# Strassen expert stage: weight renewal, GpSimd sums and input loads placed at other points

### Which function is being tuned?

```python
# q, k, v: (4, 8, 768, 48); beta: (4, 8, 768)
for t in range(S):                                   # S = 768
    y[:, :, t] = einsum('bhd,bhde->bhe', q[:, :, t], state)
    v_old = einsum('bhde,bhd->bhe', state, kt)       # kt: normalised key, vt: value
    state = state + bt * einsum('bhd,bhe->bhde', kt, vt - v_old)
x = y as (3072, 384)
p = domain_probs / (domain_probs.sum(-1) + 1e-09)    # (3072, 4)
for e in range(4):                                   # w1 (4, 384, 1024), w2 (4, 1024, 384)
    h = maximum(x @ w1[e], 0)
    out += p[:, e:e + 1] * (h @ w2[e])
return (sigmoid(out @ w_gate) * (out @ w_val)) @ w_out   # w_gate, w_val (384, 1536), w_out (1536, 384)
```

### Which lines change?

- In the attention stage the last layer of the half expert (`down`) waits for three of four low parts before its first products of tile 0, and for all four before its last ones; the end of the stage no longer waits for the stores of `part`, the next stage's loads of `acc` do.
- In the chunks, the inputs of chunk 1 are loaded ahead of `acc`, and `acc` chunks 2 to 5 behind the first weight of expert 1. The eight renewals of expert 1, which came in fours behind chunks 1 and 3, now come one by one inside chunks 3 to 5 (`FIRST`). GpSimd does the totals of block 1 ahead of all renewals.
- Input blocks 0 to 2 of the groups are loaded in chunk 5, and the blocks 3 to 11 ahead of the weights of expert 2 instead of behind them. The last `down` of chunk 5 comes behind the first product of group 0, and the product `S1 T1` of group 0 behind `S2 T2`.
- In the groups, `renew1` of group g is done in group g + 1 and `renew2` in group g + 2, each between two of the group's own copies. GpSimd makes the sums of the next renewal (`add`) before it waits for ScalarE's copy of the second weight (`low2`). The second half of the second weight is loaded one group later.

```diff
@@ -141,7 +141,7 @@
         hl_done = sem("hl_done")
         dn_rdy = sem("dn_rdy")
         part_done = sem("part_done")
-        part_stored = [sem(f"part_stored{i}") for i in range(2)]
+        part_stored = early.stored
 
         consts_in = sem("consts_in")
         beta_in = sem("beta_in")
@@ -463,7 +463,6 @@
                         store_part(m, o)
                 for o in range(2):
                     sp.wait_ge(y_out[o], 64 * NW)
-                    sp.wait_ge(part_stored[o], 16 * NW)
 
             @block.gpsimd
             def _(pool):
@@ -965,6 +964,8 @@
                         t, f = f, part
                         tile = slice(P * t, P * (t + 1))
                         if f == 0:
+                            pe.wait_ge(hl_done, KH * m + KH - 1 + t)
+                        if f == KH - 1:
                             pe.wait_ge(hl_done, KH * (m + 1))
                         for a, b in ((0, 1), (1, 0), (0, 0)):
                             last = mm(ebank[t][:, 0:KD * P], hs[a][:, f, tile], w2h[b][:, f, :],
@@ -987,6 +988,7 @@
         self.w1, self.w2 = w1[0].rearrange("(t p) f -> p t f", p=P), w2[0].rearrange("(t p) d -> p t d", p=P)
         self.probs = probs.rearrange("(t p) e -> p t e", p=P)
         self.raw_in = ctx.enter_context(nc.semaphore("halves_in"))
+        self.stored = [ctx.enter_context(nc.semaphore(f"part_stored{i}")) for i in range(2)]
         self.weights = ctx.enter_context(nc.sbuf_tensor("pn", [P, N // P, E], F32))
         self.part = nc.dram_tensor("part", (N, D), F32, kind="Internal").ap()
 
@@ -1070,7 +1072,7 @@
         DIRECT = {B11: (0, 0), B21: (1, 0), B31: (2, 0), B22: (1, 1), B32: (2, 1)}
         SUMMED = {T1: 0, T3: 1, T2: 2, T4: 3}
 
-        acc_in = [sem(f"acc_in{i}") for i in range(2)]
+        acc_in = [sem(f"acc_in{i}") for i in range(NCK)]
         x_in = [x_first_in, sem("x_in1")]
         w2_in = sem("w2_in")
         half1_hi = sem("half1_hi")
@@ -1161,45 +1163,52 @@
                             src = xc[part][s, :, SUMMED[n], :]
                         sp.dma_start(place(at, part).bitcast(F32), src).then_inc(xb_in[at % NSLOT], 16)
 
-                for c in range(NCK):
+                def load_acc(c):
                     sp.dma_start(acc[:, TT * c:TT * (c + 1), :], early.part[T * c:T * (c + 1), :]
-                                 .rearrange("(t p) d -> p t d", p=P)).then_inc(acc_in[c > 0], 16)
-                    if c == 0:
-                        load_x(1, 1)
-                        load_w2(1, 0)
+                                 .rearrange("(t p) d -> p t d", p=P)).then_inc(acc_in[c], 16)
+
+                load_x(1, 1)
+                for o in range(2):
+                    sp.wait_ge(early.stored[o], 16 * 2 * NCK)
+                load_acc(0)
+                load_w2(1, 0)
+                load_acc(1)
                 sp.wait_ge(first1, KH)
                 sp.wait_ge(first2, KH)
                 load_w1(1)
+                for c in range(2, NCK):
+                    load_acc(c)
                 for c in range(NCK):
                     if c + 2 < NCK:
                         sp.wait_ge(h_rdy, KH * (c + 1))
                         sp.wait_ge(xb_done, 4 * (c // 2) + 4)
                         load_x(c + 2, c % 2)
-                    if c == 2:
+                    if c == NCK - 1:
+                        sp.wait_ge(h_rdy, KH * (NCK - 1))
+                        sp.wait_ge(xb_done, 4 * NS)
+                        for at in range(3):
+                            load_block(at)
                         load_w2(1, 1)
                     if c % 2:
                         s = c // 2
                         sp.wait_ge(tl_done, 4 * (s + 1))
                         for part, src in enumerate((th, tl)):
                             sp.dma_start(xc[part][s].bitcast(F32), src.bitcast(F32)).then_inc(xc_out[s], 16)
-                sp.wait_ge(w1_lo, NJ)
-                load_w1(2)
-                load_w2(2, 0)
-                sp.wait_ge(h_rdy, KH * (NCK - 1))
-                for at in range(3):
-                    load_block(at)
                 sp.wait_ge(h_rdy, KH * NCK)
                 for at in range(3, 9):
                     load_block(at)
                 sp.wait_ge(o_used, KH * NCK)
                 for at in range(9, NSLOT):
                     load_block(at)
+                sp.wait_ge(w1_lo, NJ)
+                load_w1(2)
+                load_w2(2, 0)
                 at = NSLOT
                 for g in range(NG):
                     while at < 9 * NG // NJ and (at - NSLOT) // 9 * NJ + NJ - 1 <= g:
                         load_block(at)
                         at += 1
-                    if renewed(g) and which(g)[2] == NJ // 2:
+                    if renewed(g) and which(g)[2] == NJ - 1:
                         load_w2(renewed(g)[0], 1)
                     if g % (NS * NJ) == NS * NJ - 1 and 1 + g // (NS * NJ) < E - 1:
                         e = 1 + g // (NS * NJ)
@@ -1229,7 +1238,7 @@
                     pool.wait_ge(t_done, 4 * s + 3)
                     nc.gpsimd.tensor_tensor(b21, b21, b22, ALU.subtract).then_inc(t_done, 1)
 
-                def renew(e, j):
+                def add(e, j):
                     k = NJ * (e - 1) + j
                     pool.wait_ge(w1_in, 16 * e)
                     past(pool, w1_lo, k)
@@ -1243,28 +1252,44 @@
                     nc.gpsimd.tensor_tensor(s2, s1, a11, ALU.subtract).then_inc(sums_done, 1)
                     pool.wait_ge(sums_done, 4 * k + 3)
                     nc.gpsimd.tensor_tensor(s4, a12, s2, ALU.subtract).then_inc(sums_done, 1)
-                    pool.wait_ge(w1_hi, k + 1)
                     pool.wait_ge(sums_done, 4 * k + 4)
+
+                def low1(e, j):
+                    pool.wait_ge(w1_hi, NJ * (e - 1) + j + 1)
                     for raw, at in (*direct(w1raw, j), (sums[:, :, :], slice(S1, S4 + 1))):
                         last = nc.gpsimd.tensor_tensor(wc[1][:, j, at, :], raw, wc[0][:, j, at, :].bitcast(F32),
                                                        ALU.subtract)
                     last.then_inc(w1_lo, 1)
-                    pool.wait_ge(w2_hi, k + 1)
+
+                def low2(e, j):
+                    pool.wait_ge(w2_hi, NJ * (e - 1) + j + 1)
                     for f in (2 * j, 2 * j + 1):
-                        last = nc.gpsimd.tensor_tensor(w2s[1][:, f, :], w2raw[:, f % (KF // 2), :], w2s[0][:, f, :].bitcast(F32),
-                                                       ALU.subtract)
+                        last = nc.gpsimd.tensor_tensor(w2s[1][:, f, :], w2raw[:, f % (KF // 2), :],
+                                                       w2s[0][:, f, :].bitcast(F32), ALU.subtract)
                     last.then_inc(w2_lo, 1)
 
                 totals(0)
-                renew(1, 0)
-                renew(1, 1)
                 totals(1)
-                renew(1, 2)
-                renew(1, 3)
+                add(1, 0)
+                low1(1, 0)
+                add(1, 1)
+                low2(1, 0)
+                low1(1, 1)
+                low2(1, 1)
                 totals(2)
+                add(1, 2)
+                low1(1, 2)
+                add(1, 3)
+                low2(1, 2)
+                low1(1, 3)
+                low2(1, 3)
                 for e in range(2, E):
+                    add(e, 0)
                     for j in range(NJ):
-                        renew(e, j)
+                        low1(e, j)
+                        if j + 1 < NJ:
+                            add(e, j + 1)
+                        low2(e, j)
 
             @block.scalar
             def _(act):
@@ -1301,16 +1326,18 @@
                         nc.scalar.activation(hs[i][0], bank[i][:, :], ACT.Relu).then_inc(hh_done, 1)
                         if c % 2:
                             s = c // 2
-                            act.wait_ge(t_done, 4 * s + (1, 2, 3, 4)[f])
+                            act.wait_ge(t_done, 4 * s + f + 1)
                             if s and f == 0:
                                 act.wait_ge(xc_out[s - 1], 32)
                             copy(th[:, f, :], tb[:, f, :]).then_inc(th_done, 1)
+                        if (c, f) in FIRST:
+                            which_of, j = FIRST[c, f]
+                            (renew1, renew2)[which_of](1, j)
                     if c == 0:
                         split2(KH - 1)
-                    if c in (1, 3):
-                        for j in (c - 1, c):
-                            renew1(1, j)
-                            renew2(1, j)
+
+                FIRST = {(3, 1): (0, 0), (3, 2): (1, 0), (3, 3): (0, 1), (4, 0): (1, 1),
+                         (5, 0): (0, 2), (5, 1): (1, 2), (5, 2): (0, 3), (5, 3): (1, 3)}
 
                 def group(g):
                     prev = 4 * (g - 1)
@@ -1329,26 +1356,29 @@
                     act.wait_ge(p1_rdy, g + 1)
                     past(act, ql_done, prev + 1)
```

(45 more changed lines are left out.)

### What does the profiler show before the change?

The page is one execution under the profiler, slowest core; times in us unless marked ns, Lnnn a source line. Parts: engine busy times, 40 slices in busy tenths (PEclk is TensorE's granted clock), DMA queues, the critical chain, the costliest instruction groups (busy, mean ns, idle before and its releaser), DMA issues. The chain is left out here.

```text
span 1698.0 us, 37648 instructions
## 1 busy us (share of the span) xinstructions
PE 1587.5 (93%) x15674; PEld 1411.6 (83%) x15674; DVE 830.8 (49%) x1473; ACT 525.6 (31%) x1008; POOL 341.1 (20%) x503
## 2 busy tenths in 40 slices
PE   4799899999988869998999989999989999999999
PEld 3688788888878859997899978999978888888887
DVE  5788788887433335553455534555543222222221
ACT  2343444444222223232332323322243222222222
POOL 4655455544135500003200032000000000000000
PEclk9899999999999989998999989999999999999999
DMA  6335445442474263022330222301030000000000
GB/s 132 71 82 153 99 100 129 105 113 68 118 264 144 91 248 112 22 91 69 118 112 21 92 69 90 112 26 50 1 112 29 19 19 1 19 0 19 0 19 19
DMA packets 183902, 134.05 MB, mean 79 GB/s; under 512 B 84384, under 2 KB 153376, under 8 KB 183744
## 3 DMA queue, kind: packets, MB, share of 16 engines
q1 hardware_dynamic: 183744, 131.78, 26.2%
HBM read 106.59 MB, written 25.17 MB: 78 GB/s over the span
## 5 line engine op out<-in xcount | busy, mean ns | idle before, releaser
L1370 DVE SCALAR_TENSOR_TENSOR acc<-ebank,pn,acc 128x384 f32<-128x384 f32 x312 | 189.2, 611 | 84.2 <-PE ebank L1458 84.2
L1457 PE MATMUL ebank<-w2sh,hpool 128*128 128x384 f32 x576 | 196.8, 342 | 0.0
L1458 PE MATMUL ebank<-w2sh,hpool 128*128 128x384 f32 x576 | 195.6, 340 | 0.0
L1456 PE MATMUL ebank<-w2sl,hpool 128*128 128x384 f32 x576 | 194.7, 338 | 0.0
L1414 DVE SCALAR_TENSOR_TENSOR hpool<-ebank,hpool 128x512 fp32r<-128x512 f32 x144 | 99.7, 693 | 154.5 <-ACT hpool L1327 154.5
L1327 ACT ACTIVATE hpool<-ebank 128x512 fp32r<-128x512 f32 x144 | 86.2, 599 | 247.7 <-PE ebank L1458 247.6
L1709 DVE TENSOR_TENSOR prod<-gbank,gate 128x512 f32<-128x512 f32 x72 | 49.8, 691 | 207.7 <-ACT gate L1656 207.7
L1456 PE MATMUL ebank<-xpool,wch 128*128 128x512 f32 x296 | 118.7, 401 | 26.9 <-ACT ebank L1272 25.4
L1457 PEld LDWEIGHTS ebank<-w2sh,hpool 128*128 128x128 f32 x576 | 109.7, 190 | 11.9
L1458 PE MATMUL ebank<-xpool,wch 128*128 128x512 f32 x296 | 119.5, 404 | 0.0
L1456 PEld LDWEIGHTS ebank<-w2sl,hpool 128*128 128x128 f32 x576 | 110.1, 191 | 11.3
(11 more groups left out here) (209 smaller groups left out, 3632.2 us busy)
## 6 DMA issues: line engine op xcount, KB each, us to landing
xpool<-x_hi SPq DMA_DIRECT2D x34, 256.0 KB, 3.5
xpool<-x_lo SPq DMA_DIRECT2D x34, 256.0 KB, 4.3
xpool<-xc_hi SPq DMA_DIRECT2D x26, 256.0 KB, 5.5
xpool<-xc_lo SPq DMA_DIRECT2D x26, 256.0 KB, 5.9
brep<-in_beta SPq DMA_DIRECT2D x24, 256.0 KB, 5.9
k_raw<-in_k SPq DMA_DIRECT2D x12, 384.0 KB, 4.6
v_raw<-in_v SPq DMA_DIRECT2D x12, 384.0 KB, 6.0
q<-in_q SPq DMA_DIRECT2D x12, 384.0 KB, 6.6
```

The costliest lines, as they stand in the source:

```text
L1370: return nc.vector.scalar_tensor_tensor(out=rows, in0=src[:, 0:D], scalar=pn[:, tile, e:e + 1], in1=rows, op0=ALU.mult, op1=ALU.add)
L1456: mm(dst, stat[0], mov[1], start=first, stop=False, skip_group_check=True)
L1457: mm(dst, stat[1], mov[0], start=False, stop=False, skip_group_check=True)
L1458: return mm(dst, stat[0], mov[0], start=False, stop=last, skip_group_check=True)
```

### What were the times without the change?

| what | value |
| --- | --- |
| time, median of 3 runs | 1704.69 us (1703.56 to 1706.58) |
| profiled execution: its time, its span | 1700.08 us, 1698.0 us |
| PE busy, share of the span | 1587.5 us, 93% |
| PEld, DVE, ACT, POOL busy | 1411.6, 830.8, 525.6, 341.1 us |
| experts: chunks of expert 0 | about 477 to 591 us of the span |
| experts: the 36 groups | about 608 to 1250 us |

### Faster or slower?

The edit saved 3.9% of the run time.

The median after the change is 1639.41 us (1635.9 to 1642.44, 4 runs), against 1705.63 us before in the same comparison. The ratio is 0.9611, with a 95% interval of 0.9588 to 0.9634: 66 us less. The profiled execution took 1637.3 us of span against 1698.0 us.

A forecast was written before the change was run, and what follows sets the result against it. TensorE was taken to bound the span: 25.4 + 13.4 + 8.6 = 47.4 us idle, times 1.5, is 71 us; plus 2 to 3, less some 10, net 63 us. Forecast 1642 us, range 1631 to 1658 us.

The forecast's parts named there:

- The mechanism in the groups: Groups: GpSimd makes the next sums only behind a 14.55 us wait, so ScalarE stands 3.91 us and TensorE's seed is late.
- The size in the groups: Groups: 98 products or 19 us missing in 80 us, for 12.7 us of waits; in all 25.4 us idle, times 1.5.
- the factor: All parts: an idle microsecond at TensorE costs about 1.5, as the granted clock falls too.
- The chunks: Chunks: renewals in fours hold up the next chunk twice, 8.6 us idle, times 1.5.
- The start of the groups: Start of the groups: input blocks wait 13.4 us behind 2.3 MB of weights; times 1.5.
- The allowance: Group 0: some 10 us taken off, as blocks 3 to 8 still go out behind stores and the clock won't fully recover.
- The end of the attention stage: End of the attention stage: may give 2 to 3 us more.
- The rival: Groups, chunks 2 and 3: moved renewals hold up ScalarE, inputs come late; 103 us more, 1745 us; chance of slower 0.03.

### Why was the prediction right?

**The mechanism in the groups was right, and it is the main cause: 38.8 of the 60.7 us between the two profiled executions.** Before, TensorE waited six times 4.2 us while the weights of experts 2 and 3 were renewed, since GpSimd made the sums of the next renewal only behind its wait for ScalarE's copy, and ScalarE, standing for those sums, gave TensorE its seed late. With GpSimd's order changed alone, the waits fell to 0.2 us each and the kernel took 1665.3 us (1701.9 before in the same comparison). With ScalarE's copies moved alone, the waits were gone, it took 1659.9 us, and its groups took the same 569.8 us as those of the full change. Either is enough; the change has both.

**The size in the groups was right, its form was not.** The forecast counted 98 products missing in 80 us, 19 us lost for 12.7 us of waiting, and made of it a factor: an idle microsecond costs 1.5. With the sums made twice the six waits grew from 4.2 to 6.1 us, together by 11.4 us; the factor asks for 17 us more, and the kernel took 11.6 us more (7 to 16 by the interval of the ratio), its groups 12.6. What a wait adds to its length is the clock behind it. TensorE worked at half clock for 3.0 to 5.9 us after each wait: 26.0 us behind the six waits of 4.2 us, 28.6 us behind the six of 6.1 us. Half of that, 13.0 and 14.3 us, is nearly all that was lost beyond the waits, 13.4 and 14.6 us. So the extra cost was 2.2 to 2.4 us for each wait on the mean and hardly grew with its length. Why waits of the same 4.24 us were followed by stretches between 3.0 and 5.9 us long no run shows.

The Trainium skill's page "TensorE: Matmul & The Clock Gate", section "HAM oscillation — how this bites in real kernels", describes this, a wait after which the next work starts at the lower clock, and sets the loss at half the time spent there. The trace agrees: 13.0 and 14.3 us by that rule, both estimates, against 13.4 and 14.6 us.

**The chunks were right.** The forecast had 8.6 us of waits from renewals in fours, with their clock 12.9 us; the chunks became 13.7 us shorter. TensorE worked at half clock for 10.4 us behind these two waits, which makes 8.6 + 5.2 = 13.8 us. With only the renewals of expert 1 put back behind chunks 1 and 3 the waits returned (8.4 us) and the kernel took 1647.4 us, by the ratios 15 us more than with the full change, of which 13.2 us lie in the chunks.

**The start of the groups was right in the net, and that was luck: two errors cancelled.** The forecast had 13.4 us of waiting for the first input block, made 20 us of it by the factor, and took off some 10 us for blocks that still go out behind the stores. The part became 8.5 us shorter. All idle time of TensorE for loads there went from 14.8 to 6.3 us, a difference of 8.5 us. No clock was gained: TensorE still resumes once at half clock and worked at it for 4.6 us before (608.1 to 612.7 us) and for 6.2 us after (590.0 to 596.2 us), so the factor there was about 1. The allowance stood for a real thing: with blocks 3 to 8 sent ahead of the stores, the 5.9 us wait for them went and one of 6.5 us behind the stores came, at 401 to 406 GB/s, and the part took 36.0 us instead of 33.4. With only the load order put back, the input blocks behind both weights of expert 2, the part took 42.9 us.

**The end of the attention stage**, with its products waiting for fewer low parts and its end no longer waiting for the stores of `part`, was to give 2 to 3 us. From the last copy of the attention output to the next stage's first split the kernel after took 1.2 us less. That part took 24.0 to 26.2 us in the four profiled kernels without these edits and 21.8 to 23.6 in the four with them, means of 24.9 and 22.8. TensorE's wait for VectorE ahead of the expert stage's first product was 4.3 us in each of the first four and 2.8 us in each of the others. That fits, but no run isolated it; and the attention stage ahead of it ended between 448.4 and 454.4 us, more than is to be found. The profiled pair has 0.9 us more up to the first split, where the forecast had less.

**The rival** was that the renewals among each group's seeds hold up ScalarE in ten groups, and the inputs of chunks 2 and 3 come late, 103 us in all. Neither is seen: in the kernel after TensorE has no wait for ScalarE in the groups, does 204 and 203 products in the 40 us windows of the renewals, and began chunks 2 and 3 without such a wait.

The sum of the forecast was 71 + 2 to 3 - 10 = 63 us for 66 measured. It could be that close because the waits of the groups and chunks, all about 4.3 us, had the length from which the factor had been read (25.4 us of waiting became 38.8 and 8.6 became 13.7), and because the start of the groups came out right by luck.

### What carries over to other kernels?

Where a bound engine waits at regular places, follow the chain link by link over the engines that aren't bound, and look for an instruction that stands behind a wait which it doesn't need: here moving four short sums in front of one wait was worth 36 us. Count such a wait as its length plus half of the time worked at half clock behind it, not as a multiple of its length: between 6.1 and 4.2 us the second part hardly changed (2.4 and 2.2 us a wait), and at 0.2 us it was gone. And look at which of several transfers is wanted first: input blocks sent ahead of weights that were wanted later gave 9.5 us, but where a load and a store were both wanted at once and the DMA engines were full, the other order only made another engine wait.

### What did the runs show of the hardware?

- A wait of 0.2 us did not cost TensorE its clock: the granted clock stayed 1.00 behind all six in the kernel with GpSimd's order alone changed. Windows of 2 us around one:

```profile
765.00:767.00 2.00, 1.78 (x10) 1.37 (x9) 0.38 (x1) 2.00 (x6) 1.83 (x2) 1.00 0.00 0
767.00:769.00 2.00, 2.00 (x11) 1.84 (x11) 0.77 (x2) 0.85 (x2) 2.00 (x4) 1.00 0.00 0
```

- Behind waits of the same 4.24 us TensorE worked at half clock for 3.0 to 5.9 us, behind waits of 6.14 us for 3.9 to 5.9 us. In five of the first six the clock fell during the wait, in one 0.5 us after work had resumed. Each wait lost 2.2 and 2.4 us on the mean beyond its length.
- A wait of 2.8 us ahead of the expert stage's first product, the same in four profiled kernels, was followed within 0.9 us by 3.4 us at half clock in three of them and by none in the fourth.
- The attention stage, the same operations in eight profiled executions and in half of them with the later and split waits of the change, reached its last output copy after 448.4 to 454.4 us, with no order between the two halves. Effects of a few microseconds had to be read from parts of the timeline, not from the total.
